# The leftover 64 tokens of two batches in one piece of the closing product, and the loop over batches written out

**Profile.** How to read it: one execution, slowest core, us unless ns; L and a number is a source line. 1 busy time by engine, 2 the same in 40 slices (tenths; PEclk the granted TensorE clock), 3 DMA queues, 4 the chain that set the end, 5 groups by cost and what they waited for, 6 DMA issues and landing times.

```text
span 704.9 us, 13528 instructions
## 1 busy us (share of the span) xinstructions
PE 660.7 (94%) x4252; PEld 544.0 (77%) x4253; DVE 285.3 (40%) x598; ACT 219.6 (31%) x504; POOL 363.4 (52%) x226
## 2 busy tenths in 40 slices
PE   3999999936999999999999999979999999999998
PEld 2677777624778888888888888757987998998896
DVE  2666666582313332331233323236363065066031
ACT  1454554501221222222122222244433334244212
POOL 3645664226559999999999978666020020000000
PEclk9999999956999999999999999989999999999999
DMA  9999999107733434444443442342021011100101
GB/s 254 289 269 276 253 272 260 38 17 248 278 111 130 149 131 148 133 144 139 134 149 134 147 135 77 94 129 68 1 67 60 7 33 65 36 0 12 56 1 67
DMA packets 60424, 88.34 MB, mean 125 GB/s; under 512 B 5272, under 2 KB 33592, under 8 KB 60280
## 3 DMA queue, kind: packets, MB, share of 16 engines
q1 hardware_dynamic: 41976, 64.40, 31.3%
q10 hardware_dynamic: 14944, 12.24, 5.3%
q0 software_dynamic: 3472, 11.28, 5.3%
HBM read 71.89 MB, written 17.84 MB: 127 GB/s over the span
## 4 chain that ended last, share of the span: by engine, by line
PE 90%; DVE 3%; DMA 2%; issue 2%; ACT 1%; POOL 1%; SPq 0%; ACTq 0%; DVEq 0%; POOLq 0%
PE ps L726 32%; PE ps L716 25%; PE ps L658 5%; PE ps L617 4%; PE ps L760 3%; PE ps L628 3%; PE ps L723 3%; PE ps L714 2%; PE ps L727 2%; PE ps L717 2%; PE ps L646 2%; PE ps L641 2%; PE ps L741 2%; PE ps L894 1%; DMA x_rows<-x_sb 1%
## 5 line engine op out<-in xcount | busy, mean ns | idle before, releaser
L546 POOL TENSOR_TENSOR w_lo<-stage,w_hi 128x1024 f32 x48 | 115.5, 2406 | 8.0 <-POOL w_hi L544 8.0
L544 POOL TENSOR_TENSOR w_hi<-stage,zero 128x1024 f32 x48 | 92.6, 1929 | 6.1 <-issue 6.1
L716 PE MATMUL ps<-w_lo,w_hi 128*128 128x288 f32 (+2 forms) x268 | 92.3, 344 | 0.0
L500 POOL TENSOR_TENSOR q_blocks<-q_in,consts_sb 64x576 f32<-64x576 f32 x32 | 44.8, 1401 | 56.7 <-PE ps L646 44.7
L726 PE MATMUL ps<-w_lo,xt_hi 128*128 x184 | 73.3, 398 | 0.0
L726 PE MATMUL ps<-w_lo,ht_hi 128*128 x184 | 72.5, 394 | 0.2 <-issue 0.2
L1264 DVE TENSOR_TENSOR xt_lo<-ps,xt_hi 128x512 fp32r<-128x512 f32 x25 | 17.3, 692 | 131.7 <-ACT xt_hi L971 131.7
L716 PE MATMUL ps<-w_hi,w_lo 128*128 128x512 f32 (+2 forms) x201 | 69.2, 344 | 0.0
L716 PE MATMUL ps<-w_hi 128*128 128x512 f32 (+2 forms) x201 | 69.2, 344 | 0.0
L984 ACT CAST ht_hi<-ps 128x512 fp32r<-128x512 f32 x50 | 26.9, 591 | 121.2 <-PE ps L760 121.2
L978 ACT ACTIVATE h_sb<-ps 128x512 f32<-128x512 f32 x50 | 29.6, 597 | 110.4 <-PE ps L727 91.1
(11 more groups left out here) (188 smaller groups left out, 1487.1 us busy)
## 6 DMA issues: line engine op xcount, KB each, us to landing
stage<-in_w SPq DMA_DIRECT2D x64, 512.0 KB, 3.6
y_slots<-y_sb ACTq DMA_DIRECT2D x25, 256.0 KB
q_in<-in_q_t SPq DMA_DIRECT2D x16, 288.0 KB, 4.1
kn_in<-in_k_n SPq DMA_DIRECT2D x16, 288.0 KB, 6.2
k_in<-in_k_t SPq DMA_DIRECT2D x16, 288.0 KB, 5.8
v_in<-in_v_n SPq DMA_DIRECT2D x16, 288.0 KB, 7.4
x_rows<-x_sb ACTq DMA_DIRECT2D x16, 288.0 KB, 5.7
out<-out_sb SPq DMA_DIRECT2D x16, 256.0 KB, 2.0
```

The costliest lines, as they stand in the source:

```text
L500: nc.gpsimd.tensor_tensor(q_blocks[d, u, h, :].rearrange("p (c t) -> p c t", c=NC), q_in[d, u, :].rearrange("p (c t) -> p c t", c=NC), q_d ...
L544: nc.gpsimd.tensor_tensor(hi, stage[:, j % HP, :], zero[:, 0:1].broadcast_to([P, PIECE]), ALU.add).then_inc(hi_done, 1)
L546: nc.gpsimd.tensor_tensor(lo, stage[:, j % HP, :], hi.bitcast(F32), ALU.subtract).then_inc(split_done, 1)
L716: nc.tensor.matmul(to, *p, start=False, stop=False)
```

**Timings so far.**

| | before |
|---|---|
| median of 3 runs | 703.35 us (702.48 to 703.36) |
| the profiled execution: its time, its span | 706.71 us, 704.9 us |
| TensorE matmul busy | 660.7 us, 94% of the span, 4252 matmuls |
| TensorE weight load busy | 544.0 us, 77% |
| VectorE busy | 285.3 us, 40% |
| ScalarE busy | 219.6 us, 31% |
| chain that ended last | PE 90%, DVE 3%, DMA 2%, issue 2% |
| instruction queues | q8: 20 packets, 0.33 MB; q14: 12 packets, 0.10 MB |

**Task.**

```python
x = attention_with_decay(q, k, v)            # (4, 576, 512)
x = mixture_of_8_experts(x, w_gate, w_local, w1, w2)
h = np.maximum(x @ w_in, 0.0)                # (4, 576, 1024)
u, v = (h[..., :512], h[..., 512:])
mu = np.mean(v, axis=-1, keepdims=True)
var = np.mean((v - mu) ** 2, axis=-1, keepdims=True)
v_n = (v - mu) / np.sqrt(var + 1e-06)
v_s = np.einsum('ts,bsd->btd', w_spatial, v_n) + b_spatial[None, :, None]
gated = u * v_s
return (gated @ w_out).astype(np.float32)
```

**Patch.** The gate buffers `gt` become 640 columns wide instead of 576, and the x buffers behind them move. An even batch writes its 576 gate columns at 0 to 575, as before. The odd batch behind it writes its columns 0 to 511 in place and its last 64 at 576 to 639, so that columns 512 to 639 hold the last 64 tokens of both (`gate_parts`: one copy and one subtraction each in an even batch, two each in an odd one). The closing product of an even batch has four pieces; that of an odd batch five, of which the fifth is those 128 columns, copied out of PSUM by one instruction and stored by two transfers, one for each batch. Counts of the semaphores `o_ready` and `o_copied` follow (`outs_till`). The loops over batches on TensorE, ScalarE, VectorE and SyncE, which were hardware loops, are written out.

```diff
--- before.py
+++ after.py
@@ -260,9 +260,10 @@
         return x if ROWS[j] == P else x.rearrange("p k (a t) -> p k a t", a=1).broadcast_to([P, KD, 2, ROWS[j]])
 
     wsp = [second(w, 0, NJ) for w in (w_hi, w_lo)]
-    gt = [second(w, NJ * S, NM) for w in (w_hi, w_lo)]
-    x4t = [second(w, (NJ + NM) * S, KD, S + REST) for w in (w_hi, w_lo)]
-    assert (NJ + NM + KD) * S + KD * REST <= W
+    gt = [second(w, NJ * S, NM, S + REST) for w in (w_hi, w_lo)]
+    x4t = [second(w, (NJ + NM) * S + NM * REST, KD, S + REST) for w in (w_hi, w_lo)]
+    assert (NJ + NM + KD) * S + (NM + KD) * REST <= W
+    FULL = S - REST
     win = [w[:, 0, 0:KD * F2].rearrange("p (k f) -> p k f", k=KD) for w in (w_hi, w_lo)]
     wout = [w[:, 0, KD * F2:KD * F2 + NM * D].rearrange("p (k d) -> p k d", k=NM) for w in (w_hi, w_lo)]
 
@@ -400,6 +401,18 @@
             return (wsp[0][0:ROWS_V[j], j, :], wsp[1][0:ROWS_V[j], j, :], st[0:ROWS_V[j], 0:S],
                     w_spatial_t[j * P:j * P + ROWS[j], :])
 
+        def outs_till(b):
+
+            return (NJ - 1) * b + b // 2
+
+        def out_pieces(b):
+
+            return range(NJ if b % 2 else NJ - 1)
+
+        def gate_parts(b):
+
+            return [(slice(0, S), slice(0, S))] if b % 2 == 0 else [(slice(0, FULL), slice(0, FULL)), (slice(FULL, S), slice(S, S + REST))]
+
         def out_bank(j, last=False):
 
             return (3, 2, 1, 0, 4)[j] if last else 3 - j % 2
@@ -470,11 +483,14 @@
 
                     sp.dma_start(dst[REST:2 * REST], src).then_inc(stage_in[n % HP], 16)
 
-            with sp.Fori(0, B) as b:
-                for j in range(NJ):
-                    sp.wait_ge(o_copied, NJ * b + j + 2)
-                    sp.dma_start(out[ds(b, 1), j * P:j * P + ROWS[j], :].rearrange("a p d -> p (a d)"),
-                                 out_sb[0:ROWS[j], j, :]).then_inc(o_stored[j], 16)
+            for b in range(B):
+                for j in out_pieces(b):
+                    sp.wait_ge(o_copied, outs_till(b) + j + 2)
+                    if ROWS[j] == P:
+                        sp.dma_start(out[b, j * P:(j + 1) * P, :], out_sb[:, j, :]).then_inc(o_stored[j], 16)
+                    else:
+                        for k in range(2):
+                            sp.dma_start(out[b - 1 + k, FULL:S, :], out_sb[k * REST:(k + 1) * REST, j, :]).then_inc(o_stored[j], 16)
             for j in range(NJ):
                 sp.wait_ge(o_stored[j], 16 * B + 1)
 
@@ -820,7 +836,7 @@
                 if j >= 2:
                     pe.wait_ge(v_relu, NJ * b + j - 1)
                 elif not first:
-                    pe.wait_ge(o_copied, NJ * (b - 1) + 1)
+                    pe.wait_ge(o_copied, outs_till(b - 1) + 1)
                 t = slice(j * P, j * P + ROWS_V[j])
                 product(ps[:, 2 + j % 2, :],
                         [(x4t[0][:, k, t], x4t[1][:, k, t],
@@ -870,37 +886,37 @@
                             turn_4(b + 1, j, False)
 
             def out_terms(j):
-                t = slice(j * P, j * P + ROWS[j])
+                t = slice(j * P, (j + 1) * P)
                 return [(gt[0][:, k, t], gt[1][:, k, t], wout[0][:, k, :], wout[1][:, k, :]) for k in range(NM)]
 
             def out_4(b):
                 pe.wait_ge(g_lo, NM * (b + 1))
-                for j in range(NJ):
+                for j in out_pieces(b):
                     if j >= 2:
-                        pe.wait_ge(o_copied, NJ * b + j)
+                        pe.wait_ge(o_copied, outs_till(b) + j)
                     else:
                         pe.wait_ge(v_relu, NJ * (b + 1) + NJ - 1 + j)
-                    product(ps[0:ROWS[j], out_bank(j), :], out_terms(j)).then_inc(o_ready, 1)
+                    product(ps[:, out_bank(j), :], out_terms(j)).then_inc(o_ready, 1)
 
             def out_4_last(b):
 
 
                 pe.wait_ge(g_lo, NM * b + NM - 1)
-                pe.wait_ge(o_copied, NJ * b + 1)
+                pe.wait_ge(o_copied, outs_till(b) + 1)
                 for j in range(NJ):
                     first, *more = passes(out_terms(j)[:-1])
-                    nc.tensor.matmul(ps[0:ROWS[j], out_bank(j, True), :], *first, start=True, stop=False)
+                    nc.tensor.matmul(ps[:, out_bank(j, True), :], *first, start=True, stop=False)
                     for operands in more:
-                        nc.tensor.matmul(ps[0:ROWS[j], out_bank(j, True), :], *operands, start=False, stop=False)
+                        nc.tensor.matmul(ps[:, out_bank(j, True), :], *operands, start=False, stop=False)
                 pe.wait_ge(g_lo, NM * (b + 1))
                 for j in range(NJ):
                     *more, final = passes(out_terms(j)[-1:])
                     for operands in more:
-                        nc.tensor.matmul(ps[0:ROWS[j], out_bank(j, True), :], *operands, start=False, stop=False)
-                    nc.tensor.matmul(ps[0:ROWS[j], out_bank(j, True), :], *final, start=False, stop=True).then_inc(o_ready, 1)
+                        nc.tensor.matmul(ps[:, out_bank(j, True), :], *operands, start=False, stop=False)
+                    nc.tensor.matmul(ps[:, out_bank(j, True), :], *final, start=False, stop=True).then_inc(o_ready, 1)
 
             turn_and_v_0()
-            with pe.Fori(0, B - 1) as b:
+            for b in range(B - 1):
                 u_4(b)
                 spatial_4(b)
                 for j in range(NJ):
@@ -1034,20 +1050,21 @@
                                          ps[:, 4 + 2 * (m % 2):6 + 2 * (m % 2), 0:SH], ACT.Relu).then_inc(u_copied, 1)
 
             def g_hi_of(b, last=False):
-                act.wait_ge(o_ready, NJ * b + 1)
+                act.wait_ge(o_ready, outs_till(b) + 1)
                 for m in range(NM):
                     if not last:
                         for j in turned_after(m):
                             x4_hi_of(b + 1, j)
                     act.wait_ge(g_ready, NM * b + m + 1)
-                    nc.scalar.copy(gt[0][:, m, :], g_sb[:, m % 2, :]).then_inc(g_hi, 1)
+                    for of_g, to in gate_parts(b):
+                        ins = nc.scalar.copy(gt[0][:, m, to], g_sb[:, m % 2, of_g])
+                    ins.then_inc(g_hi, 1)
 
             def out_of(b, last=False):
-                for j in range(NJ):
-                    R = ROWS[j]
-                    act.wait_ge(o_ready, NJ * b + j + 2)
-                    act.wait_ge(o_stored[j], 16 * b + 1)
-                    nc.scalar.copy(out_sb[0:R, j, :], ps[0:R, out_bank(j, last), :]).then_inc(o_copied, 1)
+                for j in out_pieces(b):
+                    act.wait_ge(o_ready, outs_till(b) + j + 2)
+                    act.wait_ge(o_stored[j], (16 * b if j < NJ - 1 else 32 * (b // 2)) + 1)
+                    nc.scalar.copy(out_sb[:, j, :], ps[:, out_bank(j, last), :]).then_inc(o_copied, 1)
 
             act.wait_ge(lists_done, 1)
             act.wait_ge(v_eps, 1)
@@ -1058,7 +1075,7 @@
                 if j + 2 < NJ:
                     scale(0, j + 2)
             v_of(0)
-            with act.Fori(0, B - 1) as b:
+            for b in range(B - 1):
                 u_of(b)
                 for j in range(NJ):
                     scale(b + 1, j)
@@ -1345,15 +1362,16 @@
                         for j in turned_after(m):
                             x4_lo_of(b + 1, j)
                     dve.wait_ge(g_hi, NM * b + m + 1)
-                    V.tensor_tensor(gt[1][:, m, :], g_sb[:, k, :], gt[0][:, m, :].bitcast(F32),
-                                    ALU.subtract).then_inc(g_lo, 1)
+                    for of_g, to in gate_parts(b):
+                        ins = V.tensor_tensor(gt[1][:, m, to], g_sb[:, k, of_g], gt[0][:, m, to].bitcast(F32), ALU.subtract)
+                    ins.then_inc(g_lo, 1)
 
             V.memset(eps[:, :], 1e-6).then_inc(v_eps, 1)
             dve.wait_ge(bias_in, 16)
             for j in range(NJ):
                 x4_lo_of(0, j, True)
             norm_4(0)
-            with dve.Fori(0, B - 1) as b:
+            for b in range(B - 1):
                 gate_4(b)
                 norm_4(b + 1)
             gate_4(B - 1, True)
```

**Predicted.** TensorE was taken to bound the last stage, matmul behind matmul. The sum was 703.35 - 5.5 (removed matmuls) + 0.4 (0.1 split, 0.3 second store) = 698.2 us, range 697.2 to 700.0.

**After the run.** The edit saved 0.68% of the run time.

| | before | after |
|---|---|---|
| median | 703.36 us (702.48 to 706.98, 5 runs) | 699.85 us (698.52 to 701.63, 5 runs) |
| the profiled execution: its time, its span | 706.71, 704.9 us | 700.63, 698.9 us |
| TensorE matmul busy | 660.7 us, 4252 matmuls | 656.7 us, 4228 matmuls |
| instruction queue q8 | 20 packets, 0.33 MB | 26 packets, 0.43 MB |

The ratio after to before is 0.9932, with a 95% interval of 0.9913 to 0.9951: 3.4 to 6.1 us less, 4.8 in the middle. The ratio isn't that of the two medians, which lie 3.5 us apart, near the small end of the interval.

What follows compares the result with a forecast made beforehand.

Steps and rivals of the forecast that it cites:

- a piece of 64 weight columns is paid like one of 128: Last stage's leftover pieces on TensorE: 64-column matmuls start every 0.23 us, so pairing two batches' 64 tokens saves a whole product.
- The two removed pieces: Fifth products in the closing products of batches 0 and 2: 24 matmuls, 2 x 2.76 = 5.5 us saved.
- nothing the removed matmuls hid would come out as a wait: Turn between batches: VectorE busy 3.91 and ScalarE 4.45 of 14 us, so no new wait expected.
- writing the loops out is worth nothing: Loops over batches: writing them out removes register arithmetic off the path, worth nothing.
- the rival that three copies of the loop's code would stall TensorE by 7.8 us: Batch starts: fetching code stalls TensorE about 2.6 us each, 7.8 us, giving 706.0 us; given little, slower 0.03.
- The split of the gate copies and subtractions of the odd batches: Batches 1 and 3: two instructions for one, 0.2 us each extra, nearly fitting the last batch's 0.45 us; charged 0.1.
- the second store of the last piece: End of the last batch: leftover piece stored by two transfers of 64 rows, 0.3 us charged for the second.
- 3.22 us for five transfers: Store queue in the last batch: read as about 0.6 us per transfer, the basis of the 0.3 us charge.

**Why the prediction was right.**

The main cause of the measured gain is the 24 matmuls that are no longer made in the closing products of batches 0 and 2, on an engine that is the only bound of the last stage. TensorE's stretch, from the second batch's v products to the last matmul, fell from 183.10 to 177.52 us. With the loops written out but all five pieces kept it was 183.10 us again, and the time 0.9991 of before (0.9975 to 1.0008). With 27 more matmuls left out of the fourth pieces it fell by 5.85 us more, and the time to 0.9839 of before (0.9813 to 0.9865).

- That a piece of 64 weight columns is paid like one of 128, so that pairing two saves a whole one, was right: 2.76 us for the narrow piece, 2.72 for the paired one. The two removed pieces were put at 5.5 us; the stretch lost 5.58.
- That nothing the removed matmuls hid would come out as a wait was right. The u products behind them and the closing product of the last batch start without one, and the slack was large: with 51 matmuls gone in all, one wait of 0.26 us appeared, on the copy of a PSUM bank.
- That writing the loops out is worth nothing was right, and so was the little weight given to the rival that three copies of the loop's code would stall TensorE by 7.8 us. The fetched instructions grew from 0.33 to 0.43 MB on their queue, and TensorE's stretch with only the loops written out didn't change by a hundredth of a microsecond.
- The split of the gate copies and subtractions of the odd batches was charged 0.1 us, at 0.2 us for each extra instruction. It costs nothing. The 64-column instructions do last 0.24 us on ScalarE and 0.22 on VectorE in their records, but the pair takes only 0.09 and 0.07 us longer than the one it replaces, and the part that the last closing product waits for is still ready 0.30 us ahead of its matmul.
- The mis-sized term was the second store of the last piece: 0.3 us was charged, and the time from the start of the last copy to the end of the span (the tail) grew by 0.57, from 3.44 to 4.01 us; 0.49 of this is that the last issue ends later. The prediction read 3.22 us for five transfers as 0.6 us each and charged half of that without a reason. In the trace that row is mostly waiting: the transfers start every 0.68 us behind the copies, and one of 128 rows occupies the queue for 0.33 us. What was left out is that one of 64 rows, the kind that the change adds, occupies it for longer, 0.47 to 0.60 us. That the unhalved 0.6 would have come close to the 0.57 is chance. Moving the second transfer to ScalarE's queue brought back only about 0.2 us of it (a tail of 3.77 us), since the landing then took 0.35 us longer.
- The two traces give 5.58 - 0.57 = 5.0 us, and 703.35 less 5.0 is 698.3, for a forecast of 698.2. That the sum comes out to 0.1 us is partly luck: 0.27 too little for the store is nearly made up by the 0.1 charged for the split and the 0.08 that the saving was put too low.
- The median of 699.85 lies 1.6 us above 698.3 and only 0.15 under the upper end of the range, 700.0; two of the five runs lay above it (700.63 and 701.63). That it fell inside is in part luck too. What spreads the times lies in front of the stretch, in stages that the change doesn't touch: in six traces of these kernels the stretch starts anywhere from 515.43 to 518.34 us, and the medians of before on its three sets of runs were 703.36, 704.51 and 705.18. What causes this isn't shown. The ratio to before, 0.9932, is 4.8 us and agrees with the traces.

**What to carry to other kernels.**

On a stage where the chain of waits is matmul behind matmul, price a half-filled piece of weight columns like a full one (measured here for 64 of 128), so that pairing leftovers across batches is worth the whole piece, and the forecast is the number of matmuls times their start-to-start time (0.227 us for 512 columns here), not their records' duration (0.39 us). Then look at the last thing that is stored: every transfer that the pairing adds there is on the path, and the way it is cut decides. One transfer into two separate blocks looked simpler than two, but the tail was 8.85 us with it instead of 4.01, and the kernel took 1.0007 of before: all of the gain was lost.

**What the runs showed of the hardware.**

- A store whose destination is 2 blocks of 64 rows and whose source is 128 partitions used as much as two DMA engines (a share of 0.13 of 16, at 29 to 51 GB/s) and made the tail 8.85 us; as two transfers of 64 rows each it was 4.01. In the middle of the kernel the same transfer held nothing up: TensorE's stretch was 177.48 us, for 177.52 with two.
- With two transfers of 64 rows issued at 693.54 and 693.55 by two engines the span ended 2.64 us behind the last issue, against 2.29 for the pair issued one behind the other on one queue: the second queue saves the turn and gives back a part (3.77 us of tail for 4.01, one trace each).
- One issue on the store queue took 0.33 us for 128 rows of 512 numbers (332 to 352 ns, 16 transfers) and more for half the rows: 0.47 to 0.60 us for 64 (four transfers).
- Matmuls of 512 columns in the last stage started every 0.230 us with 64 weight columns and every 0.227 with 128 (ten in 2.30 and in 2.27 us); a product of twelve took 2.76 and 2.72 us, both at a granted clock of 1.00.
- Cutting one operation of 576 columns into 512 and 64 adds 0.09 us on ScalarE (0.77 for 0.68) and 0.07 on VectorE (0.83 for 0.76).
